# Two matrix-product layers by Strassen's seven block products, after an attention stage that does all tiles first

**Trace summary.** How to read it: one execution, slowest core, us unless ns; L and a number is a source line. 1 busy time by engine, 2 the same in 40 slices (tenths; PEclk the granted TensorE clock), 3 DMA queues, 4 the chain that set the end, 5 groups by cost and what they waited for, 6 DMA issues and landing times.

```text
span 1727.2 us, 20475 instructions
## 1 busy us (share of the span) xinstructions
PE 1701.4 (99%) x8088; PEld 1401.4 (81%) x8088; DVE 794.1 (46%) x1212; ACT 483.7 (28%) x843; POOL 187.2 (11%) x292
## 2 busy tenths in 40 slices
PE   8999999999999999999999999999999999999999
PEld 6787887888878878788888888888888888888887
DVE  8555445455364454634344343434343444434333
ACT  3342222222222222222244222222222222222222
POOL 5412102012030020200022000000000000000000
PEclk9999999999999999999999999999999999999999
DMA  6432122021121111211033000000000000100000
GB/s 167 118 77 73 27 54 50 7 63 42 33 66 37 33 42 37 68 32 43 28 114 119 22 32 18 26 24 22 28 19 31 18 32 13 37 6 25 1 25 25
DMA packets 120192, 74.76 MB, mean 43 GB/s; under 512 B 80928, under 2 KB 97312, under 8 KB 120096
## 3 DMA queue, kind: packets, MB, share of 16 engines
q1 hardware_dynamic: 114656, 55.62, 12.8%
q0 software_dynamic: 5440, 17.83, 2.7%
HBM read 54.53 MB, written 18.87 MB: 42 GB/s over the span
## 4 chain that ended last, share of the span: by engine, by line
PE 93%; DVE 4%; DMA 1%; POOL 0%; issue 0%; ACT 0%; SPq 0%; DVEq 0%
PE y_banks L463 44%; PE h_ps L440 15%; PE h_ps L441 15%; PE h_ps L445 15%; DVE prob L597 3%; PE a_banks L385 2%; PE a_banks L423 2%; PE a_banks L394 1%; DMA ring<-in_k 1%; DMA y_buf<-in_k 0%; DVE act_buf L674 0%; DMA ring<-in_q 0%; DMA ring<-in_v 0%; DVE g_lo L682 0%; POOL ring L715 0%
## 5 line engine op out<-in xcount | busy, mean ns | idle before, releaser
L440 PE MATMUL h_ps<-x_hi,wi_hi 128*128 128x512 f32 x1152 | 453.4, 394 | 0.0
L441 PE MATMUL h_ps<-x_hi,wi_lo 128*128 128x512 f32 x1152 | 449.6, 390 | 0.0
L676 DVE SCALAR_TENSOR_TENSOR act_buf<-act_buf 128x512 f32<-128x512 f32 x144 | 99.6, 692 | 459.5 <-ACT act_buf L557 459.5
L445 PE MATMUL h_ps<-x_lo,wi_hi 128*128 128x512 f32 x1152 | 308.1, 389 | 0.0
L674 DVE TENSOR_TENSOR act_buf<-h_ps,act_buf 128x512 f32<-128x512 f32 x144 | 99.3, 690 | 362.6 <-ACT act_buf L555 362.6
L557 ACT ACTIVATE act_buf<-h_ps,half 128x512 f32<-128x512 f32 x144 | 99.4, 690 | 574.7 <-PE h_ps L445 574.7
L440 PEld LDWEIGHTS h_ps<-x_hi,wi_hi 128*128 128x128 f32 x1152 | 216.8, 188 | 45.2 <-issue 1.1
L445 PEld LDWEIGHTS h_ps<-x_lo,wi_hi 128*128 128x128 f32 x1152 | 216.4, 188 | 45.3
L441 PEld LDWEIGHTS h_ps<-x_hi,wi_lo 128*128 128x128 f32 x1152 | 216.9, 188 | 44.1
L463 PE MATMUL y_banks<-g_hi,wo_hi 128*128 128x512 f32 x576 | 230.1, 400 | 0.0
L463 PE MATMUL y_banks<-g_hi,wo_lo 128*128 128x512 f32 x576 | 225.1, 391 | 0.0
(11 more groups left out here) (96 smaller groups left out, 1250.2 us busy)
## 6 DMA issues: line engine op xcount, KB each, us to landing
x_scratch<-y_buf POOLq DMA_DIRECT2D x36, 256.0 KB, 2.9
ring<-x_scratch SPq DMA_DIRECT2D x36, 256.0 KB
ring<-in_v SPq DMA_DIRECT2D x60, 144.0 KB
ring<-in_moe_w_in SPq DMA_DIRECT2D x32, 256.0 KB
ring<-in_moe_w_out SPq DMA_DIRECT2D x32, 256.0 KB
out_y<-y_buf POOLq DMA_DIRECT2D x32, 256.0 KB, 2.6
ring<-in_k SPq DMA_DIRECT2D x56, 144.0 KB
ring<-in_q SPq DMA_DIRECT2D x496, 16.0 KB
```

The lines of the kernel that those rows point to most:

```text
L440: e.matmul(bank, wi_hi[:, f, c, :], x_hi[:, n % 2, c, :], start=c == 0, stop=False)
L441: e.matmul(bank, wi_lo[:, f, c, :], x_hi[:, n % 2, c, :], start=False, stop=False)
L445: i = e.matmul(bank, wi_hi[:, f, c, :], x_lo[:, n % 2, c, :], start=False, stop=c == KC - 1)
L676: e.scalar_tensor_tensor(buf, buf, 1.0, buf, ALU.min, ALU.mult).then_inc(s_q2, 1)
```

**Old kernel.**

| | before |
|---|---|
| time, median of 3 (lowest to highest), us | 1728.05 (1728.01 to 1732.6) |
| profiled execution: its own time, us | 1728.97 |
| its span, us | 1727.2 |
| PE busy, us (share) | 1701.4 (99%) |
| PE weight loads busy, us (share) | 1401.4 (81%) |
| DVE busy, us (share) | 794.1 (46%) |
| ACT busy, us (share) | 483.7 (28%) |
| POOL busy, us (share) | 187.2 (11%) |
| DMA, MB moved; mean GB/s | 74.76; 43 |

**Computes.**

```python
def _attn_ref(q, k, v):               # q, k, v: (8, 8, 576, 64), f32
    B, H, S, D = q.shape
    pool = 8
    Sp = S // pool                    # 72
    scale = 1.0 / np.sqrt(D)
    k_p = k.reshape(B, H, Sp, pool, D).mean(axis=3)
    v_p = v.reshape(B, H, Sp, pool, D).mean(axis=3)
    scores = scale * np.matmul(q, k_p.transpose(0, 1, 3, 2))
    scores = scores - np.max(scores, axis=-1, keepdims=True)
    attn = np.exp(scores)
    attn = attn / (np.sum(attn, axis=-1, keepdims=True) + 1e-09)
    return np.matmul(attn, v_p)

x = attn_out.transpose(0, 2, 1, 3).reshape(4608, 512)
h = x @ moe_w_in                      # (512, 2048)
x = (h - np.tanh(h)) @ moe_w_out      # (2048, 512)
h = x @ moe2_w_in
g = np.where(h >= 1, h, np.where(h <= -1, 0.0, (h + 1) ** 2 / 4))
return g @ moe2_w_out                 # (4608, 512)
```

**Patch.** Nothing of the shown step structure stays. The tokens are now five blocks per layer (1024, 1024, 1024, 768 and 768 tokens), each halved, so that a block is a 2x2 matrix product done with Strassen's seven products (in the form that reuses partial sums). A block has a phase A, the seven products for each of 8 pairs of 128-row stretches of h, and a phase B, seven products with 8 stretches each. A unit (one product's stretch) is 6 matmuls of 512 (or 384) columns; in phase B of layer 2 the tokens are the stationary side, and a unit is 12 (or 9) matmuls of 256 columns. VectorE adds up the partial results, applies the gate, forms the sums of g (`stash` keeps all of g of a block) and of x, and takes low parts; ScalarE takes high parts. The sums of the weights are formed and split once, GpSimd and the two others doing it, written to DRAM scratch, and read back for every block in pieces of 512 KB (ring of six). Attention runs ahead of both layers, two tiles at a time in 20 groups; its results go through DRAM scratch. The `warm` matmuls are gone. q is transposed on TensorE for all tiles, and the scores of one head contract over 64 rows instead of a pair of heads over 128.

The core of the diff (new lines; the old program's `stages` and its five engine programs are replaced):

```diff
-    NT = 512
-    NB = TOK // NT
-    LAG = 2
-    RING = 6
+    FP = FF // (2 * P)
+    TILE0 = [0, 8, 16, 24, 30]
+    NB = len(TILE0)
+    N = 2 * NB
+    HALF = [512, 512, 512, 384, 384]
+    HW = [HALF[n % NB] for n in range(N)]
+    COL0 = [TILE0[n % NB] * P for n in range(N)]
+    M1, M2, M3, M4, M5, M6, M7 = range(7)
+    ORDER_A = [M1, M6, M7, M5, M2, M4, M3]
+    ORDER_B = [M1, M5, M2, M3, M6, M7, M4]
+    UNITS = 7 * FP
+    DBL = UNITS // 2
+    WR, GR, ST = 6, 4, 3
+    LEAD = 3
...
+        X_STEPS = [((M1, M3), ()), ((M2,), (("lo", M1), ("t", M5))), ((M5,), (("t", M7),)), ((M7,), (("lo", M5),)),
+                   ((), (("lo", M7),)), ((), (("lo", M3), ("t", M6))), ((M6,), (("lo", M2),)), ((), (("lo", M6),)),
+                   ((), (("t", M4),)), ((M4,), ()), ((), (("lo", M4),))]
+        X_AT = (0, 44)
...
+        # tensor_program
...
+            def phase_a(n):
+                hw = HW[n]
+                for p in range(FP):
+                    a = FP * n + p
+                    for i, m in enumerate(ORDER_A):
+                        u = unit_a(n, p, i)
+                        w = u // 2
+                        if u % 2 == 0:
+                            e.wait_ge(wr_in[w % WR], 16 * (w // WR + 1))
+                        if p == 0:
+                            e.wait_ge(s_xlo, x_count(n, 1, X_LO, m))
+                        if m == M1 and a:
+                            e.wait_ge(s_gate, 4 * (a - 1) + 2)
+                        elif m == M6 and a:
+                            e.wait_ge(s_u2, a)
+                        elif m == M7 and a:
+                            e.wait_ge(s_c21, a)
+                        elif m == M5 and a:
+                            e.wait_ge(s_c12, a)
+                        elif m == M2:
+                            e.wait_ge(s_m1, a + 1)
+                        elif m == M4:
+                            e.wait_ge(s_u3, a + 1)
+                        elif m == M3:
+                            e.wait_ge(s_c22, a + 1)
+                        bank = a_ps[{M1: 0, M2: 0, M6: 1, M7: 2, M4: 2, M5: 3, M3: 3}[m]][:, 0:hw]
+                        wu = wr[:, w % WR, u % 2, :].rearrange("p (c l m) -> p c l m", c=2, l=2)
+                        fresh = m in (M1, M6, M7, M5)
+                        for c in range(2):
+                            for j, (wl, xl) in enumerate(((0, 0), (0, 1), (1, 0))):
+                                ins = e.matmul(bank, wu[:, c, wl, :], xc[:, m, c, xl, 0:hw], start=fresh and c == 0 and j == 0,
+                                               stop=c == 1 and j == 2, skip_group_check=True)
+                        ins.then_inc(s_unit, 1)
+            def phase_b(n):
+                hw = HW[n]
+                for u in range(UNITS):
+                    m, p = b_unit(u)
+                    g = UNITS * n + u
+                    w = unit_b(n, u) // 2
+                    if u % 2 == 0:
+                        e.wait_ge(wr_in[w % WR], 16 * (w // WR + 1))
+                    e.wait_ge(s_ghi, g + 1)
+                    if p == 0:
+                        if m == M1 and n:
+                            e.wait_ge(s_y["c21"], n)
+                        elif m == M5 and n:
+                            e.wait_ge(s_y["u3"], n)
+                        elif m == M2:
+                            e.wait_ge(s_y["m1"], n + 1)
+                        elif m == M3:
+                            e.wait_ge(s_y["m5"], n + 1)
+                        elif m == M6:
+                            e.wait_ge(s_y["c11"], n + 1)
+                        elif m == M7:
+                            e.wait_ge(s_y["m53"], n + 1)
+                        elif m == M4:
+                            e.wait_ge(s_y["u2"], n + 1)
+                    bank = b_ps[m in (M5, M3, M7)]
+                    fresh = p == 0 and m not in (M2, M3)
+                    wu = wr[:, w % WR, u % 2, :].rearrange("p (l n) -> p l n", l=2)
+                    gu = gr[:, g % GR, :, :]
+                    if layer_of(n) == 0:
+                        for s in range(2):
+                            part = slice(s * P, (s + 1) * P)
+                            e.matmul(bank[:, s, 0:hw], wu[:, 0, part], gu[:, 0, 0:hw], start=fresh, stop=False, skip_group_check=True)
+                            e.matmul(bank[:, s, 0:hw], wu[:, 1, part], gu[:, 0, 0:hw], start=False, stop=False, skip_group_check=True)
+                        e.wait_ge(s_glo, g + 1)
+                        for s in range(2):
+                            part = slice(s * P, (s + 1) * P)
+                            ins = e.matmul(bank[:, s, 0:hw], wu[:, 0, part], gu[:, 1, 0:hw], start=False, stop=p == 7, skip_group_check=True)
+                    else:
+                        subs = hw // P
+                        for s in range(subs):
+                            dst = bank[:, s // 2, s % 2 * 256:(s % 2 + 1) * 256]
+                            lhs = gu[:, 0, s * P:(s + 1) * P]
+                            e.matmul(dst, lhs, wu[:, 0, :], start=fresh and s % 2 == 0, stop=False, skip_group_check=True)
+                            e.matmul(dst, lhs, wu[:, 1, :], start=False, stop=False, skip_group_check=True)
+                        e.wait_ge(s_glo, g + 1)
+                        for s in range(subs):
+                            dst = bank[:, s // 2, s % 2 * 256:(s % 2 + 1) * 256]
+                            ins = e.matmul(dst, gu[:, 1, s * P:(s + 1) * P], wu[:, 0, :], start=False, stop=p == 7, skip_group_check=True)
+                    ins.then_inc(s_unit, 1)
+            e.wait_ge(s_ident, 2)
+            for i in STEPS:
+                if group(i + 1):
+                    scores(i + 1)
+                done, now = group(i - 1), group(i)
+                uses = {use[0:1] + use[2:]: use for use in tr_uses(i)}
+                for j in range(2):
+                    for t in done[j:j + 1]:
+                        attend(t)
+                    if ("q", j) in uses:
+                        transpose_q(i + 2, j)
+                    if j and ("k", 0) in uses:
+                        transpose_k(uses[("k", 0)][1], 0)
+                    for t in now[j:j + 1]:
+                        transpose_p(t)
+                if ("k", 1) in uses:
+                    transpose_k(uses[("k", 1)][1], 1)
+            for n in range(N):
+                phase_a(n)
+                phase_b(n)
...
+        # scalar_program
+            def g_hi(n, u):
+                m, p = b_unit(u)
+                g = UNITS * n + u
+                if g >= GR:
+                    gb, gu = divmod(g - GR, UNITS)
+                    e.wait_ge(s_unit, unit_b(gb, gu) + 1)
+                if m == M1:
+                    e.wait_ge(s_gate, 4 * (FP * n + p) + 2)
+                elif m == M5:
+                    e.wait_ge(s_t1, FP * n + p + 1)
+                elif m in (M2, M3):
+                    e.wait_ge(s_gate, 4 * FP * (n + 1))
+                else:
+                    e.wait_ge({M6: s_t2, M7: s_t3, M4: s_t4}[m], FP * n + p + 1)
+                e.activation(gr[:, g % GR, 0, 0:HW[n]], stash[:, stash_of(m), p, 0:HW[n]], ACT.Copy).then_inc(s_ghi, 1)
...
+        # vector_program
...
+            for n in range(N):
+                hw = HW[n]
+                p_ps, q_ps, r_ps, s_ps = (a_ps[i][:, 0:hw] for i in range(4))
+                for p in range(FP):
+                    a = FP * n + p
+                    u2, u3 = ev[:, 0, 0, 0:hw], ev[:, 0, 1, 0:hw]
+                    e.wait_ge(s_unit, unit_a(n, p, 1) + 1)
+                    e.wait_ge(s_m1, a + 1)
+                    e.tensor_tensor(u2, u2, q_ps, ALU.add).then_inc(s_u2, 1)
+                    late = list(w_late(n, p))
+                    for wu in late[0:2]:
+                        w_lo(wu)
+                    e.wait_ge(s_unit, unit_a(n, p, 2) + 1)
+                    e.wait_ge(s_u2, a + 1)
+                    e.tensor_tensor(u3, u2, r_ps, ALU.add).then_inc(s_u3, 1)
+                    for wu in late[2:4]:
+                        w_lo(wu)
+                    if p >= FP - LEAD:
+                        g_lo(n, p - (FP - LEAD))
+                    e.wait_ge(s_unit, unit_a(n, p, 3) + 1)
+                    e.wait_ge(s_u3, a + 1)
+                    if a == 0:
+                        for i in range(2):
+                            e.wait_ge(xs_out[i], 16 * TILES // 2)
+                    e.tensor_tensor(stash[:, 3, p, 0:hw], u3, s_ps, ALU.add).then_inc(s_c22, 1)
+                    for wu in late[4:7]:
+                        w_lo(wu)
+                    gate(n, p, 0)
+                    gate(n, p, 1)
+                    e.wait_ge(s_unit, unit_a(n, p, 5) + 1)
+                    e.tensor_tensor(stash[:, 2, p, 0:hw], u2, r_ps, ALU.add).then_inc(s_c21, 1)
+                    e.wait_ge(s_unit, unit_a(n, p, 6) + 1)
+                    e.tensor_tensor(stash[:, 1, p, 0:hw], u2, s_ps, ALU.add).then_inc(s_c12, 1)
+                    gate(n, p, 2)
+                    gate(n, p, 3)
```

(169 more changed lines are left out.)

1218 lines of the change are left out of this document (608 added, 610 removed).

**Outcome.** The kernel now needs 11.8% more time.

| | before | after |
|---|---|---|
| time, median (lowest to highest), us | 1729.38 (1728.01 to 1732.6), 4 runs | 1934.67 (1927.48 to 1940.89), 4 runs |
| ratio, 95% interval | 1 | 1.118 [1.114, 1.123] |
| profiled execution, us; its span, us | 1728.97; 1727.2 | 1931.17; 1929.2 |

The kernel became 11.8% slower. The forecast was 1690 us, with 1620 to 1765 as its range.

The account below looks back on a forecast made before the run. The prediction took TensorE to bound the kernel. It summed 1403 us of products, 245 of attention and start, 35 for VectorE in phase B and 7 for seams and the end to 1690 us, range 1620 to 1765.

Parts of the forecast that it names:

- The products: Matmuls of both layers: seven products for eight leave 7/8 of the columns, 1403 us instead of 1569, 166 us less.
- the splits of the weights: Attention steps: weight splits counted only within VectorE's some 8 us per group of two tiles; no term for their stores.
- the streamed reads of the weights: Weights streamed in the layers at some 200 to 250 GB/s, against a scaled limit of 260; expected just to fit.
- Attention all first: Attention ahead of the layers, no longer hidden: 22 steps of 10 us and 25 us of start, 245 us, 87 more than before.
- the rival: Attention: thin matmuls leave TensorE at 1.2 GHz, a step takes about 13 us, 1765 us in all; chance of slower 0.26.
- VectorE in phase B: Phase B: about 77 us of VectorE a block against 76 of TensorE, unevenly spread; allowed 3.5 us a block, 35 in all.

**Why the prediction was wrong.**

**The products: right.** The forecast took 7/8 of the columns at an unchanged price, 1403 us instead of 1569. A block of 1024 tokens takes 155 us in layer 1 once nothing else holds it, where the spacing of the matmuls, 0.227 us for 512 columns, gives 152.6 us. The 256-column matmuls of layer 2 follow each other every 0.12 us, as estimated (0.107 of columns and 0.014 fixed; 672 of them take 81.0 us). By these distances the seven products did save about 166 us. They were outweighed by what had to be built around them.

**The main cause of the miss, and the step that failed: the splits of the weights have no term in the layers' sum.** The forecast counted weight splits only as a part of VectorE's 8 us a step in attention; their stores to DRAM, and whoever waits for these, it put at nothing. Each split piece is staged in one of three buffers and stored, and ScalarE, in its fixed order, waits for a buffer's store to land before it goes on to the tanh and so to the gates that TensorE waits for. A store of 256 KB landed 3.9 to 5.0 us after its issue in the median (fourteen of the 224 faster, 2.4 us), and in layer 1 these landings are 16% of the chain that ended last, about 135 us. Leaving the splits out took 170 us off the span (1929 to 1759 us), of the 239 us between the span and the forecast: 139 us in layer 1, 842 to 703 us, and 33 us in attention, 327 to 294 us. A ring of five buffers, with every split still made and the same bytes moved, took 102 us off the whole (1935 to 1833 us), 89 of them in layer 1: that much was the wait for a buffer, and not bandwidth or the passes themselves. Of the other 50 us in layer 1, 28 lie in the first block, where the stores still hold 28% of the chain of its phase A with five buffers; how the rest divides between landings, reads and passes was not separated. The forecast had asked only whether the streamed reads of the weights would fit, and with three buffers they nearly did: they are under 4% of layer 1's chain.

**Attention all first: right in direction, too small.** The forecast gave 245 us, 25 of start and 22 steps of 10, which is 87 us more than before. It took 327 us, 82 more than forecast; 33 of these go when the splits are left out. The first scores start at 28.6 us, so the start was nearly right. Of the 19 distances from one group's scores to the next, fifteen are 12.2 us in mean (11.0 without splits), 33 us above the forecast together. The other four, 19 to 28 us, are 95 us together (81 without splits), 55 us above it. In three of them a new pair of batches begins, and the chain holds a weight store (9.5, 11.0 and 10.6 us) and behind it the pooled k that comes back from DRAM (7.0, 6.8 and 7.6 us); without splits the first still shows both, and the two others a read of x for layer 1 of 9.9 and 10.8 us. The forecast had priced a step as engine work with hand-overs and had no such round trip. This is read from the chains; no run tested it. The end, from the last scores to layer 1, took 21 us with a wait of 10.2 us for a store of results, 9 us less than three steps of the forecast.

**The clock: the mechanism of the rival was there, its size was not.** I had named the low clock as the strongest way to slower, at 3 us more a step and 1765 us in all. The granted clock was 0.60 from 50 to 290 us, and the thin matmuls took nearly double (eight transposes 1.72 us, against 0.79 us before). But with the splits left out, raising the clock from 0.67 to 0.84 with two small matmuls ahead of each wait gave only 14 us and left the four long steps as they were, halving the scores and value products gave 23 us, and with the splits in place the same small matmuls gave nothing. TensorE shares this stage's chain with hand-overs and DMA. What made the kernel so much slower was not this rival.

**VectorE in phase B: smaller than allowed; the loop in layer 2's phase A was missed.** I allowed 35 us for VectorE in all ten blocks. Without splits layer 1 is 703 us against 692 us of matmuls, so its share was under 12 us, and layer 2's phase B runs at the spacing of its matmuls in the blocks of 1024 tokens (81 us) and within 2 us of it in the others. It was layer 2's phase A that took 82 and 67 us (blocks of 1024 and 768 tokens) where 76 and 58 us are needed, some 36 us in five blocks, because VectorE and ScalarE hand four quarters of h to each other in a loop of 10.3 us, against 9.5 us of matmuls. VectorE was busy for only 70% of the whole kernel. The step that failed here is that I compared sums of busy time and looked for no loop. Leaving out one of ScalarE's two passes brought phase A to 76 and 58 us, and letting VectorE form the next quarter ahead of the gate took 25 us off layer 2.

In sum, from span to span: 166 us saved by fewer products, against 169 us more for attention and start (158 to 327 us), 139 us of the splits in layer 1, and about 36 us of the loop in layer 2; the remaining 24 us of the 202 us are phase B and the seams of layer 1 (12 us) and the end (12 us).

With five buffers and the new order the kernel took 1802 us. With the splits left out it took 1761 us, and 1746 us with two small matmuls ahead of each wait as well, still above 1729 us; with the 25 us of the new order in layer 2 that would be about 1721 us, an estimate from these runs. So only a kernel that had its splits nearly for free would be faster than the one before. Hiding attention again between the products was not tried.

**What to carry to other kernels.**

Before counting what a cheaper algorithm saves in the main engine, list the side work that it adds and find for each wait in it what stands behind it in the same engine's order. A wait for a DMA's landing needs enough buffers to cover the landing time, or a place in an order where nothing urgent follows. And where two engines hand pieces to each other, add up one round of the loop and compare it with the step, whatever their busy shares are. Work spread between large matmuls costs TensorE its own matmuls alone, here 158 us with the start and the end; moved ahead of them it costs the whole chain of its hand-overs and transfers, here 327 us, with TensorE at its low clock for much of it.

**What the runs showed of the hardware.**

- The landing time of a store is long and uneven under load. For 256 KB of split weights it was 3.9 us (56 stores issued by SyncE in attention), 4.7 and 5.0 us (154 by GpSimd) in the median, 2.4 us for fourteen others by SyncE, and up to 11.0 us on the chain in the attention stage, with the DMA engines busy for 0.73. The Trainium skill names about 2.0 us as the fixed cost of one DMA on GpSimd's path, most of it completion (DMA: Bandwidth & Descriptors, Anatomy of one DMA — SWDGE (gpsimd) path); these stores carry data and share the engines with loads, so the rows don't separate that part.
- Streaming 256 KB of weights a unit did not slow the matmuls of a phase A at 199 GB/s (no splits) or at 308 GB/s with stores beside it (ring of five, DMA engines busy for 0.90): 336 matmuls in 76 to 77 us. At 375 GB/s, with the DMA engines busy for 0.98, a phase A of 384-column matmuls took 62 us, where it took 58 us without splits.
- Matmuls of 256 columns, each with its own load of 128x128 weights, follow each other every 0.12 us, with no penalty beyond their columns and some 0.014 us.
- Two small matmuls ahead of each wait raised the granted clock in the attention stage from 0.67 to 0.84, six to 0.92; two were the better trade (280 against 301 us, and 294 us with none).
